# Attention's entry: the carry's products on VectorE, and a new order of the third to fifth chunk

**Profile.** The page is one execution under the profiler, slowest core; times in us unless marked ns, Lnnn a source line. Parts: engine busy times, 40 slices in busy tenths (PEclk is TensorE's granted clock), DMA queues, the critical chain, the costliest instruction groups (busy, mean ns, idle before and its releaser), DMA issues. The chain is left out here.

```text
span 894.5 us, 15322 instructions
## 1 busy us (share of the span) xinstructions
PE 845.0 (94%) x5931; PEld 787.5 (88%) x5931; DVE 580.9 (65%) x836; ACT 523.7 (59%) x807; POOL 159.6 (18%) x165
## 2 busy tenths in 40 slices
PE   5779999999998979999998999999999999999998
PEld 4567778777796879999998889999999999999997
DVE  5795898889653867688644665555555555656553
ACT  7785889877643215556425556556555655555554
POOL 2542345335420043323320000000000000000000
PEclk8997999999999989999999999999999999999999
DMA  4431343411316055667531120000001000000000
GB/s 161 139 121 41 107 161 107 133 54 55 110 43 229 3 190 191 251 240 269 197 86 59 54 62 27 27 27 27 27 1 43 12 27 27 27 27 1 27 1 27
DMA packets 27239, 76.50 MB, mean 86 GB/s; under 512 B 3624, under 2 KB 16800, under 8 KB 25120
## 3 DMA queue, kind: packets, MB, share of 16 engines
q1 hardware_dynamic: 24864, 69.33, 22.9%
q0 software_dynamic: 2304, 6.20, 2.2%
HBM read 63.22 MB, written 12.19 MB: 84 GB/s over the span
## 5 line engine op out<-in xcount | busy, mean ns | idle before, releaser
L1776 DVE SCALAR_TENSOR_TENSOR tb<-tb,ps_ffn 128x384 f32<-128x384 f32 x128 | 65.2, 551 | 111.7 <-ACT tb L1725 111.7
L1804 PE MATMUL ps_ffn<-x_hi,w_ffn_hi 128*128 128x384 f32 x384 | 130.0, 339 | 3.8 <-DVE tb L1776 3.7
L1804 PE MATMUL ps_ffn<-w_ffn_hi,g_hi 128*128 128x384 f32 x384 | 131.6, 343 | 1.0 <-DVE g_lo L1784 1.0
L1806 PE MATMUL ps_ffn<-w_ffn_hi,g_lo 128*128 128x384 f32 x384 | 129.5, 337 | 0.0
L1805 PE MATMUL ps_ffn<-w_ffn_lo,g_hi 128*128 128x384 f32 x384 | 129.5, 337 | 0.0
L1805 PE MATMUL ps_ffn<-x_lo,w_ffn_hi 128*128 128x384 f32 x384 | 129.1, 336 | 0.0
L1806 PE MATMUL ps_ffn<-x_hi,w_ffn_lo 128*128 128x384 f32 x384 | 129.0, 336 | 0.0
L1721 ACT ACTIVATE tb<-tb 128x768 f32<-128x768 f32 x64 | 54.2, 846 | 91.8 <-DVE tb L1770 91.8
L1784 DVE TENSOR_TENSOR g_lo<-tb,g_hi 128x768 fp32r<-128x768 f32 x64 | 61.3, 959 | 58.4 <-ACT g_hi L1732 58.4
L1732 ACT ACTIVATE g_hi<-tb 128x768 fp32r<-128x768 f32 x64 | 54.2, 847 | 69.4 <-DVE tb L1776 69.4
L1804 PEld LDWEIGHTS ps_ffn<-x_hi,w_ffn_hi 128*128 128x128 f32 x384 | 72.1, 188 | 6.8 <-DVE tb L1776 5.8
(11 more groups left out here) (225 smaller groups left out, 1854.3 us busy)
## 6 DMA issues: line engine op xcount, KB each, us to landing
w_raw<-w_in SPq DMA_DIRECT2D x16, 1536.0 KB, 6.8
qk<-qk_in SPq DMA_DIRECT2D x24, 384.0 KB, 3.4
v<-v_in SPq DMA_DIRECT2D x24, 192.0 KB, 3.4
x_all<-x_sb SPq DMA_DIRECT2D x4, 1152.0 KB, 4.7
xg<-x_all SPq DMA_DIRECT2D x24, 192.0 KB, 2.6
out<-ob SPq DMA_DIRECT2D x24, 192.0 KB, 1.9
re<-a_re_in SPq DMA_DIRECT2D x7, 576.0 KB, 4.0
im<-a_im_in SPq DMA_DIRECT2D x7, 576.0 KB, 5.0
```

The costliest lines, as they stand in the source:

```text
L1776: dve.scalar_tensor_tensor(t[:, f], t[:, f], 1.0, psH[j % 2][:, f], ALU.subtract, ALU.mult)\
L1804: pe.matmul(out_ap, l_hi, r_hi, start=start, stop=False)
L1806: return pe.matmul(out_ap, l_lo, r_hi, start=False, stop=stop)
```

**Old kernel.**

| | before |
|---|---|
| time, median of 3 runs | 896.7 us (896.12 to 900.63) |
| time of the profiled execution | 896.24 us |
| its span | 894.5 us |
| TensorE (PE) busy | 845.0 us, 94% |
| VectorE (DVE) busy | 580.9 us, 65% |
| ScalarE (ACT) busy | 523.7 us, 59% |
| GpSimd (POOL) busy | 159.6 us, 18% |

**Task.**

```python
mag = np.sqrt(a_re * a_re + a_im * a_im)
scale = np.minimum(mag, 0.999) / (mag + 1e-06)
a_re_n, a_im_n = (a_re * scale, a_im * scale)
for t in range(S):                      # B, H, S, D = 4, 8, 768, 48
    ar, ai = (a_re_n[:, :, t, :, None], a_im_n[:, :, t, :, None])
    new_re = ar * S_re - ai * S_im
    new_im = ar * S_im + ai * S_re
    kv = np.einsum('bhd,bhde->bhde'.replace('bhde->', 'bhe->'), k[:, :, t], v[:, :, t])
    S_re, S_im = (new_re + kv, new_im)
    y[:, :, t] = np.einsum('bhd,bhde->bhe', q[:, :, t], S_re)
```

**Change tried.** The function carry moves from GpSimd's list to VectorE's, with the same three products. In the lists of ScalarE, VectorE and TensorE the order changes: in chunk 2, wrap(s) stands ahead of the rotation of q, and carry_on(2) and log_ratio(3) go to chunk 3; columns stand ahead of log_norm(3); log_tan(3) and log_re(4) stand behind evacuate_three; TensorE makes chunk 4's transposes ahead of an angle sum, and the turn of the carry at a later place in each unit.

```diff
--- before.py
+++ after.py
@@ -202,33 +202,15 @@
                 pool.tensor_tensor(krot[par][:, :, 1, :], heads_of(k_c), heads_of(sin[w % 2][:, r]), ALU.mult)\
                     .then_inc(k_rotated, 1)
 
-            def carry(w):
-                rows = LEN[w] - no_carry(w)
-                pool.wait_ge(ge_in, ge_count(w + 1))
-                if w > 1:
-                    pool.wait_ge(g_tr, w - 1)
-                pool.tensor_tensor(g_mid[0:rows], g_rows[0:rows, 0], g_rows[0:rows, 1], ALU.mult).then_inc(g_prod, 1)
-                pool.wait_ge(g_exp, w)
-                pool.wait_ge(g_prod, w)
-                for part in range(2):
-                    op = pool.tensor_tensor(g_both[0:rows, :, part], heads_of(g_mid[0:rows]), heads_of(g_rows[0:rows, 2]),
-                                            ALU.mult)
-                op.then_inc(g_pre, 1)
-
             square(2)
             rotate_k(0)
             rotate_k(1)
             for n in range(NT):
                 k, w = phase(n)
-                if n == 0:
-                    carry(1)
-                if n != 1 and k == 2 and w < NU:
-                    carry(w)
                 if n + 2 < NT:
                     rotate_k(n + 2)
                 if n == 1:
                     square(3)
-                    carry(2)
                 if k == 1 and n and w + 1 < NU:
                     square(w + 1)
 
@@ -463,16 +445,16 @@
                 elif n == 2:
                     result(1)
                     angle(3)
+                    evacuate_three(3)
                     act.preload_act_table_set(LOG_EXP)
                     log_tan(3)
-                    evacuate_three(3)
-                    log_norm(3)
                     evacuate_last(3)
                     columns(2)
+                    log_norm(3)
                 elif n == 3:
-                    log_re(4)
                     result(2)
                     evacuate_three(4)
+                    log_re(4)
                     decays(s)
                     evacuate_last(4)
                     decays(s + 1)
@@ -558,6 +540,19 @@
                 dve.wait_ge(th_round, n + 1)
                 dve.tensor_tensor(frac[w % 2][:, r], sums_of(n), turns[n % 2][:], ALU.subtract).then_inc(th_frac, 1)
 
+            def carry(w):
+                rows = LEN[w] - no_carry(w)
+                dve.wait_ge(ge_in, ge_count(w + 1))
+                if w > 1:
+                    dve.wait_ge(g_tr, w - 1)
+                dve.tensor_tensor(g_mid[0:rows], g_rows[0:rows, 0], g_rows[0:rows, 1], ALU.mult).then_inc(g_prod, 1)
+                dve.wait_ge(g_exp, w)
+                dve.wait_ge(g_prod, w)
+                for part in range(2):
+                    op = dve.tensor_tensor(g_both[0:rows, :, part], heads_of(g_mid[0:rows]), heads_of(g_rows[0:rows, 2]),
+                                           ALU.mult)
+                op.then_inc(g_pre, 1)
+
             def decay_qk(n):
                 par, (w, r) = n % 2, place(n)
                 dve.wait_ge(qk_in[par], 16 * (n // 2 + 1))
@@ -659,6 +654,7 @@
                     log_mag(2)
                     wrap(4)
                     add_kv(0)
+                    carry(1)
                     rotate_q(2)
                     wrap(5)
                     log_ratio(2)
@@ -674,29 +670,34 @@
                 elif n == 2:
                     mask(2)
                     add_kv(2)
+                    wrap(s)
                     rotate_q(4)
                     log_mag(3)
-                    wrap(s)
                     wrap(s + 1)
-                    log_ratio(3)
-                    carry_on(2)
+                    carry(2)
                 elif k == 0:
                     mask(n)
                     if w < NU:
                         log_mag(w)
                         wrap(s + 1)
-                    advance(n)
+                    if n % NC < CK:
+                        add_kv(n)
                     rotate_q(n + 2)
                     if w < NU:
                         wrap(s + 2)
+                    if n % NC < CK:
+                        carry_on(n)
+                    if w < NU:
                         log_ratio(w)
                 elif k == 1:
                     mask(n)
+                    if n == 3:
+                        carry_on(2)
+                        wrap(s + 2)
+                        log_ratio(3)
                     if w + 1 < NU:
                         tangent(w + 1)
                     advance(n)
-                    if n == 3:
-                        wrap(s + 2)
                     rotate_q(n + 2)
                     if w < NU:
                         highest(w)
@@ -704,9 +705,11 @@
                     mask(n)
                     advance(n)
                     rotate_q(n + 2)
+                    if w < NU:
+                        carry(w)
                     if w + 1 < NU:
+                        wrap(START[w + 1])
                         lowest(w + 1)
-                        wrap(START[w + 1])
                 if n == CHECK:
                     limits()
                 if n == NT - 1:
@@ -776,9 +779,6 @@
                 k, w = phase(n)
                 s = START[w] if w < NU else NT
                 more = n + 1 < NT
-                if k == 0 and n > 2 and w - 1 < NU:
-                    pe.wait_ge(state_ok, kv_index(n))
-                    carry_turn(w - 1)
                 for hh in range(2):
                     pe.wait_ge(qk_ok, n * 4 + 2 * hh + 2)
                     if n:
@@ -796,7 +796,10 @@
                     carry_turn(1)
                     log_sums(s)
                 elif n == 3:
+                    turn(4, range(3))
                     angle_sums(s + 2)
+                    pe.wait_ge(kv_read, 3)
+                    carry_turn(2)
                 elif k == 0 and n > 2 and w < NU:
                     angle_sums(s + 1)
                 elif k == 1 and w < NU:
@@ -810,7 +813,7 @@
                         mm = pe.matmul(psKV[0:2 * D, h * D:(h + 1) * D], krot[par][:, h].rearrange("p r d -> p (r d)"),
                                        v_t[par][:, h * D:(h + 1) * D], start=True, stop=True)
                     mm.then_inc(kv_sum, 1)
-                if more:
+                if more and n != 3:
                     turn(n + 1, range(3))
                 if n == 0:
                     angle_sums(s + 2)
@@ -822,6 +825,9 @@
                     angle_sums(s + 2)
                 elif k == 1 and w < NU:
                     log_sums(s + 1)
+                if k == 0 and n > 2 and w - 1 < NU:
+                    pe.wait_ge(kv_read, kv_index(n) + (c < CK))
+                    carry_turn(w - 1)
                 if c:
                     pe.wait_ge(state_ok, b * CK + c)
                 if n:
@@ -847,9 +853,6 @@
                         elif k == 2 and w + 1 < NU:
                             angle_sums(START[w + 1])
                 mm.then_inc(y_sum, 1)
-                if n == 2:
-                    pe.wait_ge(kv_read, 3)
-                    carry_turn(2)
                 if n == 3:
                     log_sums(s + 2)
 
```

**Predicted.** No engine was taken as full where the change acts; the entry is a chain between engines, worst in the third chunk. 896.7 - 6.0 (entry) - 1.0 (remaining units) = 889.7 us, range 885.5 to 895.0.

**After the run.** Run time went down by 0.62%.

| | before | after |
|---|---|---|
| median of 17 runs | 896.7 us (893.29 to 900.63) | 890.58 us (888.53 to 893.67) |
| ratio, with its 95% interval | | 0.9938 (0.9926 to 0.9949) |
| profiled execution, its span | 896.24 us, 894.5 us | 891.07 us, 889.2 us |
| TensorE, VectorE, ScalarE, GpSimd busy | 845.0, 580.9, 523.7, 159.6 us | 842.5, 583.6, 524.2, 134.7 us |

A forecast was written before the change was run, and what follows sets the result against it.

The forecast's parts named there:

- 6.0 us at the entry: Attention's entry, worst in the third chunk: the logarithm sum was to come at about 75.9 us instead of 81.86.
- The angle sum in the third chunk keeps the full clock and waits no more: Third chunk on TensorE: angle sum at about 64.5 us instead of 67.23, at full clock, without the 3.26 us wait.
- The first carry on VectorE loses 1.4 us: At the entry: carry(1) on VectorE ahead of the second rotation, log_ratio behind it; loss of 1.4 us inside the 6.0.
- The wait is long because the carry on GpSimd stretches the rotation to 3.10 us: Third chunk: q's cosine product takes 3.10 us (0.56 elsewhere) beside GpSimd's carry products; rotation and log_mag precede the awaited fraction.
- 1 us over the rest of attention: Remaining units: a carry adds some 1.7 us to VectorE, gives back 0.7 or more; TensorE stops waiting; 1 us gained.
- The way to slower, 12 us through VectorE: VectorE's extra 1.7 us reaches TensorE in each of seven units (12 us): about 902.5 us; slower had chance 0.07.

**Why the prediction held in its total and missed in two of its terms.**

**The main cause of the outcome is the new order of the engines' lists, above all in chunks 2 and 3; that the carry's products went from GpSimd to VectorE had no part in the gain that can be measured.** The kernel went from 896.7 to 890.58 us (0.9938, interval 0.9926 to 0.9949). With the carry's products back on GpSimd and the new order kept it took 890.51 us (0.9932), and with the products on VectorE in the old order 901.02 us, slower than before (1.0037, interval 1.0013 to 1.0061). In the old order two waits of TensorE were due one behind the other in the third chunk: one of 3.26 us for a fraction of VectorE, and behind it one for ScalarE's last copy of the transposed chunk, which did not show while the first was there. Moving the fraction alone ahead of the rotation of q brought the second one to light (2.43 us) and no gain (0.9996, interval 0.9976 to 1.0016); the new order with the fraction alone put back had a wait of 3.96 us and no gain that can be told from zero (0.9984, interval 0.9964 to 1.0004). With both gone, the scores of chunk 3 start 10.03 us behind those of chunk 2 instead of 17.60, and as much (10.03 or 10.04 us) in all three kernels that keep the new order and only put carries back. Which of the other moves on ScalarE and TensorE removed the second wait was not tried one by one, and no run has the new order in chunks 2 and 3 alone. In the traces, 3.9 of the 5.05 us of lead at the last chunk are there at chunk 4.

**The prediction's sum was 896.7, less 6.0 us at the entry (the third chunk), less 1.0 us in the rest of attention.** It gave 889.7; measured were 890.58, within the range of 885.5 to 895.0 and faster by over 0.5%, as forecast. The medians show 6.1 us of the 7.0 forecast, the spans of the two profiled executions 5.3. That it came so close was in part luck, since terms that were wrong made up for each other. Point by point:

- *The angle sum in the third chunk keeps the full clock and waits no more.* Right. It was to come at about 64.5 us; it came at 66.64, in a trace that was already 3.94 us late at the scores of chunk 2. Counted from there, the third and fourth chunk gave 7.8 us (31.68 to 23.86), where the prediction had 7.4 (6.0 and the 1.4 of the next point). What the prediction did not name is the second wait, for ScalarE's last copy; it was right here because the new order removes that one as well. The 7.8 us are not fixed either: in the three kernels with the new order and carries back, where chunk 2 had been late by 1.0 us at most, the stretch took 25.07 to 25.44 us, a gain of 6.2 to 6.6 us.
- *The first carry on VectorE loses 1.4 us.* This term was mis-sized in the trace. Behind the first carry TensorE had a new wait of 0.98 us and one of 0.83 us that had been 0.56, and then a clock of 0.64 from 50 to 58 us; the loss at the scores of chunk 2 was 3.94 us. The logarithm sum forecast for 75.9 us came at 77.95, 3.9 us ahead of before and not 6.0. The old order with the carries on VectorE shows the same: waits of 0.99 and 0.84 us, a clock of 0.63, a loss of 3.83 us; while before, and the same kernel with the fraction alone moved, with this carry on GpSimd, kept the full clock there. Yet the price isn't fixed: with the first carry alone put back on GpSimd the kernel took 890.75 us, no less; and in two other traces with it on VectorE the scores of chunk 2 were late by 0.3 and 0.5 us only, where the low clock had come earlier, from 39 to 44 us. Argued, not shown: TensorE at the low clock is then itself the late one, so that VectorE's 1.6 us go unseen.
- *The wait is long because the carry on GpSimd stretches the rotation to 3.10 us.* The stretch is real, but its removal was not what took the wait away, and this is the step of the prediction that failed in its reasoning: it put two cures into one sum and did not ask what either does alone. From the scores of chunk 2 to the angle sum it is 12.16 us before and 10.41 with the carries moved and the order left alone (the cosine product takes 0.56 us there, and the wait for the fraction is still 1.52 us, with a new one of 1.45 us for the carry). With the fraction alone moved it is 8.73 us. With the new order it is 7.63 us, and it is 7.63 us whether the carries are on VectorE or on GpSimd: the fraction stands ahead of the rotation, and a stretch of the rotation is off its path.
- *1 us over the rest of attention.* The size was right (3.88 us of lead at chunk 4, 5.05 at the end: 1.2 us) by luck, as the content was not. It is a loss of 1.9 us up to chunk 18 and a gain of 3.1 us behind it. The loss comes with fractions that are late since the carry stands ahead of them on VectorE (TensorE's waits for fractions are 4.7 us, 2.1 before). With the later carries on GpSimd the lead grew by 1.0 us from chunk 4 to chunk 17, and with them on VectorE it fell by 1.7 or 1.9 us; but on GpSimd 3.9 or 4.0 us were then lost at one place, between chunks 17 and 18, behind a wait of 1.94 us. The gain is at the last unit's carry (from the scores of chunk 18 to those of 21 it is 27.93 us before, and 24.87 in all five kernels with the new order), whose turn had cost 1.39 us of waiting and a slow spell (scores 3.52 us, now 2.05). Some 1.4 us of that are the turn's new place: the kernel with the fraction alone moved, in the old order and with the same wait of 1.39 us but without the slow spell, took 26.30 us.
- *The way to slower, 12 us through VectorE.* It did not come, though a carry was dearer on VectorE than the 1.7 us that were said. From 30 to 270 us VectorE paid 17.9 us for the eight carries (9.2 for g_mid, 8.7 for g_both), 2.2 us each, and its rotations fell from 54.8 to 42.5 us, 1.5 us a carry where 0.7 or more had been said. So 5.6 us were added, 0.7 us a unit; about 2 us reached TensorE, by the loss up to chunk 18.

VectorE's rows for this, by line, in before and then in after (busy us, mean ns of one):

```profile
L575 DVE TENSOR_TENSOR qrot<-qk,sin 128x384 f32<-128x384 f32 x23 | 31.5, 1370 | 0.0
...
L574 DVE TENSOR_TENSOR qrot<-qk,cos 128x384 f32<-128x384 f32 x23 | 23.3, 1011 | 2.0
```

```profile
L570 DVE TENSOR_TENSOR qrot<-qk,sin 128x384 f32<-128x384 f32 x23 | 29.7, 1291 | 0.0
L569 DVE TENSOR_TENSOR qrot<-qk,cos 128x384 f32<-128x384 f32 x23 | 12.8, 559 | 2.0
L548 DVE TENSOR_TENSOR g_mid<-g_rows 2x384 f32<-2x384 f32 (+1 forms) x8 | 9.2, 1144 | 0.0
L552 DVE TENSOR_TENSOR g_both<-g_mid,g_rows 2x384 f32<-2x384 f32 (+1 forms) x16 | 8.7, 582 | 0.8
```

The cosine product, alone, is 0.56 us; beside GpSimd's products it was 3.10 us. After the move the same happens to the small g_mid product, 0.53 us alone and 1.34 beside the rotation of k on GpSimd; both are in the timeline of VectorE after, the first where GpSimd has nothing to do:

```profile
72.25 0.53 DVE L548 TENSOR_TENSOR g_mid<-g_rows 3x384 f32<-3x384 f32 x1
...
149.93 1.34 DVE L548 TENSOR_TENSOR g_mid<-g_rows 2x384 f32<-2x384 f32 x1
```

The Trainium skill, "SBUF — State Buffer", section "Who interferes with whom", has a rule for this: a VectorE instruction with two inputs in SBUF and a GpSimd instruction that reads SBUF get in each other's way, and the one that came second is held up. The traces agree in that both operations read two SBUF tensors and that the same operation takes the one time or the other. The 2.5 us that the cosine product gained are more than one of GpSimd's products takes (two of them took 2.79 us), so more than one went ahead of it.

What stays open is whether the later carries are better on GpSimd. With them there the kernel took 887.85 us (0.9906, interval 0.9880 to 0.9932), 0.3% below the changed kernel's ratio with intervals that just overlap; with all carries there it took 890.51 us (0.9932).

**What to carry to other kernels.**

Where an engine stands before two releasers in a row, moving one may show nothing, as here (0.9996): look behind the wait that the profile names for the next operand that is due, and move both, or predict no gain. Price each part of a change that has several by itself, above all a move to another engine: here it was no part of the gain, and in the old order it cost 0.4%. And put an operation that the bottleneck waits for (a turn, a transpose of a small operand) behind work that is ready; that was worth 1.4 us at the last unit, and 3.1 where the clock had fallen behind the wait.

**What the runs showed that was not expected.**

- In the kernel after, two waits of 0.98 and 0.83 us, 0.9 us apart, were followed by TensorE's lower level of clock (granted clock 0.64 from 50 to 58 us), and a single wait of 2.17 us ahead of 40.4 us in the same execution by none. In four of the eight traces, all of the new order, the single wait was followed by it (0.66 to 0.69 from 39 to 44 us). In three of these four the clock from 26 to 34 us had been 1.00, in the fourth and in the other four 0.79; what decides it stays open. Likewise two waits of 1.15 and 0.71 us between the scores of chunks 3 and 4 were followed by the lower level in the kernels with the first or the later carries back on GpSimd, and not in after. A price read from one trace as a fall of the clock is thus a chance of that price.
- Because of this the single execution of a profile misleads by some us: the one with the fraction alone moved was 4 us faster than its kernel's median, the one with the fraction put back 4 us slower. Orders of events were read from profiles here, and times from medians.
